# Gated attention with a two-level expert stage: the state's decay multiplication is issued by GpSimd instead of VectorE

## Chip, cores and metric

The kernel runs on one core of a Trainium2 chip. The metric is the device time of one execution in microseconds (us). TensorE multiplies matrices, VectorE (DVE in the profile) and ScalarE (ACT) do elementwise work, GpSimd (POOL) does a little elementwise work and issues DMAs, SyncE (SP) issues DMAs.

## What is computed

Three stages follow each other; the change lies in the first, an attention with a complex decay, over 768 positions, 4 batches, 8 heads of width 48:

```python
for t in range(S):
    new_re = ar * S_re - ai * S_im
    new_im = ar * S_im + ai * S_re
    kv = np.einsum('bhd,bhe->bhde', k[:, :, t], v[:, :, t])
    S_re, S_im = (new_re + kv, new_im)
    y[:, :, t] = np.einsum('bhd,bhde->bhe', q[:, :, t], S_re)
...
x = _moe_ref(x=x, **moe_kwargs)
return _moe2_ref(x=x, **moe2_kwargs)
```

The second stage gives each of 3072 tokens to one of 8 experts of capacity 384 in the order of the logits and runs the experts' two layers; the third skips some tokens, takes the best expert for the others and adds the weighted result.

## The kernel before

Attention is done by chunks of 128 positions: 6 chunks (c) by 4 batches (b) give 24 steps, s = 4c + b. The real and imaginary parts of the cumulative decay are folded into queries and keys, so that within a chunk there are scores (TensorE), a causal mask (VectorE, `mask`, L1170, two instructions a step), and rows of output (TensorE). Between chunks each batch carries a state of 96 x 8 x 48 values. `outer(s)` on TensorE (L789) forms the chunk's new keys by values in a PSUM bank; `add(s)` on VectorE (L1195, L1190 in the first chunk) adds the old state to it and writes the sum to `xs`; `update(s)` (L1203) multiplies `xs` by the decay of the whole chunk and writes `state[b]`, which `rows(s + 4)` on TensorE reads. There is one `xs`, so `add(s + 1)` waits for `state_ready`, that is, until `update(s)` has read it. `update(s)` also waits until `rows(s)` is done with the old state. The first chunk (s below 4) has no separate multiplication, the last (s from 20) none at all: 16 instructions, `update(4)` to `update(19)`.

Beside this run the "waves" of the next chunk: its magnitudes, logarithms, phases and levels (cumulative sums along the chunk, as VectorE scans), sines and cosines (ScalarE), products with queries and keys (VectorE L1154, L1123), and the copies that pack these products into the layout of the matmuls (DMAs: cosine parts by SyncE, sine parts by GpSimd, L351). The work is split in two halves g of the channels. VectorE's order is written out by hand: a generator gives the waves' instructions, and every step takes so many units of it between `mask`, `add` and `update`:

```python
first, second, third = ((4, 0, 4), (0, 4, 2), (0, 2, 2), (0, 4, 2))[s % B]
```

By its engine's queue, a step of VectorE is: `fill(first)`, in a chunk's first step `take_decay`; `mask` twice; `add(s - 1)`; `fill(second)`; `update(s - 1)`; `fill(third)`; `take_logits(s - 2)`. So step 4c has the phases of half 0 (L1075, L1079, scan L1083, L1086, L1089, L1091), step 4c + 1 those of half 1 and the two level scans (L1098), step 4c + 2 the products of half 0, step 4c + 3 the products of half 1, two halvings (L1107) and the ratios of the next chunk but one (L1138, L1139, L1066).

GpSimd's queue goes by chunks n, and chunk n of this loop is worked on during steps 4(n - 1) to 4n - 1: two `magnitude` additions (L336; each waits for `carried` of its half, written at the end of that half's phases), then per half two `pack_sines` (for a = 1 six DMAs, for a = 3 five, each behind its own product), so a burst of 11 DMAs per half, then two `log_steps` subtractions (L343). All engines run their queues in order, and a wait holds everything behind it.

Of the kernel before, what the change touches and what calls it, by code (L numbers as in the profile page):

```python
# [8 lines left out]
ALU = mybir.AluOpType  # L9
# [28 lines left out]
def build(nc, q, k, v, a_re, a_im, split, ends, w11, w12, sk2, g2, w21, w22, out, B, H, S, D):  # L38
    P = 128
    NC = S // P  # L40
# [7 lines left out]
    SD = 2 * D  # L48
    HD = 64
# [26 lines left out]
    with ctx:  # L76
        ev = Events(nc, ctx)
# [40 lines left out]
        def at(cols, dt=F32):  # L118
            n = cols if dt in (F32, I32) else (cols + 1) // 2
            piece = arena[:, off[0]:off[0] + n]  # L120
            off[0] += n
            assert off[0] <= ARENA, off[0]
            return piece if dt == F32 else piece.bitcast(dt)
# [7 lines left out]
        state = [at(H * HD) for _ in range(B)]  # L131
        xs = at(H * HD)
        decay = [at(H * B) for _ in range(2)]
# [50 lines left out]

        block = ctx.enter_context(nc.Block())

        def half(t, g):
            return t[:, g * HALF:(g + 1) * HALF]

        def by_tile(t, g):  # L190
            return half(t, g).rearrange("p (j t) -> p j t", t=P)
# [6 lines left out]
        STEPS = B * NC  # L198
        PACKS, SINES = 16 * 11, 16 * 11

        def blocks_of(n, g, a):

            src, dst, width, row, step = ((ep, queries, QW, 0, P + SD), (qn, queries, QW, D, P + SD),
                                          (en, keys, KW, 0, P), (kn, keys, KW, D, P))[a]
            to, tiles = dst[n % 2].rearrange("p (j w) -> p j w", w=width), by_tile(src, g)
            six, two = slice(6 * g, 6 * g + 6), slice(TILES + 2 * g, TILES + 2 * g + 2)
            thirty_two = tiles[SD:P, 0:4, :]
            blocks = []
            if step == P:
                blocks.append((to[row:row + 32, two, :].rearrange("p j (e t) -> p (j e) t", e=2), thirty_two))  # L210
            for e in range(2):
                cols = slice(e * step, e * step + P)
                if step != P:
                    blocks.append((to[row:row + 32, two, cols], thirty_two[:, e:4:2, :]))
                blocks.append((to[row:row + D, six, cols], tiles[e * D:(e + 1) * D, :, :]))
                blocks.append((to[row + 32:row + D, two, cols], tiles[SD + 16 * e:SD + 16 * e + 16, 4:6, :]))
            return blocks

        @block.sync
        def _(sp):  # L220
            def load_decays(n, g):
                cols = slice(g * HALF, (g + 1) * HALF)
                if n >= 1:
                    sp.wait_ge(ev("ratio_parts"), 2 * (2 * (n - 1) + g + 1))
                sp.dma_start(half(are, g), a_re[n, :, cols]).then_inc(ev(f"decays_in{g}"), 16)
                sp.dma_start(half(aim, g), a_im[n, :, cols]).then_inc(ev(f"decays_in{g}"), 16)
# [92 lines left out]
        def _(pool):  # L319
# [13 lines left out]
            def magnitude(n, g):  # L333
                pool.wait_ge(ev("squared"), 2 * (2 * (n - 1) + g + 1))
                pool.wait_ge(ev("carried"), 2 * (n - 1) + g + 1)
                pool.tensor_tensor(half(mg, g), half(mg, g), half(t1, g), ALU.add).then_inc(ev("mag2"), 1)  # L336

            def log_steps(n, g):

                pool.wait_ge(ev("tangent"), 2 * n + 2)  # L340
                pool.wait_ge(ev("halved"), 2 * n + g + 1)
                pool.wait_ge(ev("corrections"), 2 * n + g + 1)
                pool.tensor_tensor(half(t2, g), half(t2, g), half(t1, g), ALU.subtract).then_inc(ev("log_steps"), 1)  # L343

            def pack_sines(n, g, a):

                if n >= 2:
                    pool.wait_ge(ev("rows_ready"), B * (n - 1))
                pool.wait_ge(ev("products"), 4 * (2 * n + g) + a + 1)
                for dst, src in blocks_of(n, g, a):  # L350
                    pool.dma_start(dst, src).then_inc(ev(f"sines_packed{g}"), 16)  # L351

            for n in range(NC):
                if n + 1 < NC:
                    for g in range(2):
                        magnitude(n + 1, g)
                for g in range(2):
                    for a in (1, 3):
                        pack_sines(n, g, a)
                if n + 1 < NC:  # L360
                    for g in range(2):
                        log_steps(n + 1, g)

            link(pool.memset(onesb[:, :], 1.0))
            link(pool.memset(ustrict[:, :], 1.0))
# [42 lines left out]
            for n in range(E):  # L408
                p = n % 2
# [649 lines left out]
        def _(dve):  # L1059
# [105 lines left out]
            def mask(s, j):  # L1165

                dve.wait_ge(ev("scores"), 2 * s + j + 1)
                if s >= 2:
                    dve.wait_ge(ev("rows_ready"), s - 1)
                dve.tensor_tensor(masked_sb[s % 2][:, j * 512:(j + 1) * 512].rearrange("p (i e t) -> p i e t", i=2, e=2),  # L1170
                                  psum[:, 2 * j:2 * j + 2, :].rearrange("p i (u t) -> p i u t", t=P)[:, :, 0:4:3, :],
                                  ucum[:, :].unsqueeze(1).unsqueeze(1).broadcast_to([P, 2, 2, P]), ALU.mult)\
                   .then_inc(ev("masked"), 1)

            def take_decay(c):
                dve.wait_ge(ev("scores"), 2 * B * c + 1)
                dve.tensor_copy(decay[c % 2][0:SD, :], bank[0][0:SD, 2 * P - 32:2 * P]).then_inc(ev("decay_taken"), 1)

            def heads(t, d=HD):
                return t[0:SD, 0:H * HD].rearrange("p (h d) -> p h d", d=HD)[:, :, 0:d]  # L1180

            def spread(c, b, d=HD):
                return decay[c % 2].rearrange("p (h b) -> p h b", b=B)[0:SD, :, b].unsqueeze(2).broadcast_to([SD, H, d])

            def add(s):
                c, b = s // B, s % B
                dve.wait_ge(ev("outer_ready"), s + 1)
                if c == 0:
                    dve.wait_ge(ev("decay_taken"), 1)
                    dve.tensor_tensor(heads(state[b]), heads(bank[4]), spread(c, b), ALU.mult).then_inc(ev("summed"), 1)  # L1190
                    dve.wait_ge(ev("summed"), s + 1)
                    dve.sem_inc(ev("state_ready"), 1)
                else:
                    dve.wait_ge(ev("state_ready"), s)
                    dve.tensor_tensor(heads(xs, D), heads(bank[4], D), heads(state[b], D), ALU.add).then_inc(ev("summed"), 1)  # L1195

            def update(s):
                c, b = s // B, s % B
                if c >= 1:
                    dve.wait_ge(ev("summed"), s + 1)  # L1200
                    dve.wait_ge(ev("decay_taken"), c + 1)
                    dve.wait_ge(ev("rows_ready"), s + 1)
                    dve.tensor_tensor(heads(state[b], D), heads(xs, D), spread(c, b, D), ALU.mult).then_inc(ev("state_ready"), 1)  # L1203

            def take_logits(s):
                c, b = s // B, s % B
                n = b * NC + c
                dve.wait_ge(ev("x_taken"), s + 1)
                parts = x_rows[s % 2][:, :].rearrange("p (i w) -> p i w", w=XW)[:, :, SD:XW]
                dve.tensor_reduce(lg[:, n * E:(n + 1) * E], parts.rearrange("p i e -> p e i"), axis=AX.X, op=ALU.add)\  # L1210
                   .then_inc(ev("logits_taken"), 1)
# [18 lines left out]
            def fill(units):  # L1230
                for _ in range(units):
                    next(stream, None)

            for s in range(STEPS):
                first, second, third = ((4, 0, 4), (0, 4, 2), (0, 2, 2), (0, 4, 2))[s % B]
                if s == 0:
                    fill(2)
                if s < STEPS - B:
                    fill(first)
                if s % B == 0 and s < STEPS - B:  # L1240
                    take_decay(s // B)
                mask(s, 0)
                mask(s, 1)
                if 1 <= s <= STEPS - B:
                    add(s - 1)
                if s < STEPS - B:
                    fill(second)
                if 1 <= s <= STEPS - B:
                    update(s - 1)
                if s < STEPS - B:  # L1250
                    fill(third)
                if s >= 2:
                    take_logits(s - 2)
# [322 lines left out]
```

## Time and profile before

| | us |
|---|---|
| median of 3 runs | 928.43 |
| lowest, highest | 921.32, 928.86 |
| the profiled execution, its time | 915.32 |
| its span, first to last instruction | 913.3 |

In the page, busy time of each engine is given with its share of the span; a digit string shows it over 40 equal slices. In the timeline a line gives start, duration, engine, source line, operation and operand shapes, and in brackets the idle time before it with what ended it. Instructions of a kind that follow each other are merged (x2, x11), with the time from the first's start to the last's end. Attention takes the span's first 280 us.

### The profile page before, as it was taken

The page shows a single profiled execution, that of the slowest core. Times are in us where ns is not written, and L with a number is a line of the kernel's source. Part 1 is how long each engine was busy: PE and PEld are TensorE (multiplying, and loading weights), DVE is VectorE, ACT ScalarE, POOL GpSimd, SP SyncE. Part 2 cuts the span into 40 slices and gives each one's busy share as a digit, 9 for nine tenths or more (in the row PEclk, how much of TensorE's full clock was granted, in tenths as well). Part 3 has the DMA queues.
Part 4 walks back from the last instruction along what each step waited for, and adds up shares of the span by engine and source line. Part 5 has one row for each costly group of instructions (what it writes and reads, how often), then busy time and mean ns, then how long its engine had stood idle before and what let it go on. Part 6 is the DMA issues. An engine that isn't in the chain of part 4 may idle for free.

```text
span 913.3 us, 15007 instructions
## 1 busy us (share of the span) xinstructions
PE 749.9 (82%) x5481; PEld 560.9 (61%) x5481; DVE 456.0 (50%) x1201; ACT 314.9 (34%) x579; POOL 224.4 (25%) x284
## 2 busy tenths in 40 slices
PE   0077878989884289999999999999793999999994
PEld 0066767879773146665666566566462777777873
DVE  5989999999944736463646363632015000000000
ACT  9779788786611011211111111221120222222220
POOL 0455464645251010202020201033522000000000
PEclk9998998798997569999999999999796899999998
DMA  8183765748240303131313130453313899899870
GB/s 273 44 279 95 254 168 200 206 174 252 75 132 27 139 28 139 53 139 53 138 53 139 51 141 28 164 188 126 124 42 118 319 316 315 314 320 318 311 236 19
DMA packets 92394, 148.62 MB, mean 163 GB/s; under 512 B 21733, under 2 KB 69857, under 8 KB 91568
## 3 DMA queue, kind: packets, MB, share of 16 engines
q1 hardware_dynamic: 64576, 114.73, 36.9%
q0 software_dynamic: 11456, 24.03, 8.5%
q10 hardware_dynamic: 16304, 9.09, 3.4%
q8 instruction: 36, 0.59, 0.3%
q14 instruction: 22, 0.18, 0.1%
HBM read 112.58 MB, written 19.34 MB: 144 GB/s over the span
## 4 chain that ended last, share of the span: by engine, by line
PE 61%; DVE 23%; issue 6%; DMA 5%; ACT 2%; POOL 1%; SPq 1%; ACTq 0%; DVEq 0%; POOLq 0%
PE bank L890 15%; PE bank L903 14%; PE bank L1020 8%; PE bank L1030 8%; PE bank L843 5%; DMA arena<-sorted 4%; DVE arena L1083 2%; PE bank L777 2%; DVE arena L1123 2%; DVE arena L1170 2%; DVE arena L1154 2%; PE bank L927 2%; DVE arena L1098 1%; DVE arena L1075 1%; DVE arena L1089 1%
## 5 line engine op out<-in xcount | busy, mean ns | idle before, releaser
L890 PE MATMUL bank<-arena 128*128 128x384 f32 x384 | 147.1, 519 | 5.5 <-issue 5.5
L903 PE MATMUL bank<-arena 128*128 128x384 f32 x384 | 138.6, 496 | 0.0
L777 PE MATMUL bank<-arena 96*128 96x224 f32 (+1 forms) x384 | 87.8, 391 | 30.2 <-DVE arena L1170 16.2
L1020 PEld LDWEIGHTS bank<-arena 128*128 128x128 f32 x816 | 95.6, 195 | 6.0 <-issue 1.8
L777 PEld LDWEIGHTS bank<-arena 96*128 96x128 f32 x384 | 77.7, 221 | 34.8 <-issue 32.3
L1020 PE MATMUL bank<-arena 128*128 128x128 f32 x816 | 95.8, 278 | 1.4 <-issue 1.4
L1505 DVE SCALAR_TENSOR_TENSOR arena<-bank,arena 128x384 f32<-128x384 f32 x17 | 10.5, 617 | 172.1 <-PE bank L1030 172.1
L890 PEld LDWEIGHTS bank<-arena 128*128 128x128 f32 x384 | 69.2, 196 | 41.0 <-issue 9.6
L1030 PE MATMUL bank<-arena 128*128 128x384 f32 x272 | 93.4, 486 | 0.0
L903 PEld LDWEIGHTS bank<-arena 128*128 128x128 f32 x384 | 68.3, 191 | 34.9
L351 POOL DMA_DIRECT2D arena<-arena x132 | 73.3, 568 | 53.8 <-DVE arena L1123 45.6
L416 POOL DMA_INDIRECT arena<-rows,arena x24 | 24.9, 1036 | 222.5 <-DVE arena L1333 217.3
L639 ACT ACTIVATE arena<-bank 128x384 f32<-128x384 f32 x64 | 31.4, 491 | 137.3 <-PE bank L890 134.5
L1030 PEld LDWEIGHTS bank<-arena 128*128 128x128 f32 x272 | 49.1, 190 | 27.0
L702 ACT ACTIVATE arena<-bank 128x128 f32<-128x128 f32 x136 | 36.0, 277 | 84.2 <-PE bank L1020 84.2
L843 PEld LDWEIGHTS bank<-arena 128*15 128x15 bf16 x1344 | 36.4, 88 | 40.6 <-DVE arena L1349 32.8
L433 POOL DMA_INDIRECT out<-arena x17 | 16.7, 982 | 181.4 <-DVEq L1509 181.4
L843 PE MATMUL bank<-arena 128*15 128x8 bf16 x1344 | 42.1, 166 | 17.9 <-DVE arena L1349 17.8
L1355 DVE TENSOR_REDUCE arena<-bank 15x1 f32<-15x8 f32 x56 | 8.6, 154 | 80.0 <-PE bank L843 80.0
L753 PE MATMUL bank<-arena,ends_sb 128*96 128x12 f32 x20 | 2.8, 253 | 54.1 <-DMA arena<-arena 54.1
L336 POOL TENSOR_TENSOR arena<-arena 128x768 f32<-128x768 f32 x10 | 31.3, 3132 | 63.0 <-DVE arena L1091 63.0
L632 ACT COPY arena<-bank 128x384 f32<-128x384 f32 x24 | 11.5, 479 | 99.3 <-PE bank L879 93.2
(237 smaller groups left out, 1178.6 us busy)
## 6 DMA issues: line engine op xcount, KB each, us to landing
arena<-in_moe_w SPq DMA_DIRECT2D x50, 1536.0 KB, 7.4
arena<-arena POOLq DMA_DIRECT2D x48, 144.0 KB, 3.2
arena<-arena SPq DMA_DIRECT2D x46, 144.0 KB, 3.5
arena<-in_v SPq DMA_DIRECT2D x6, 1024.0 KB, 9.9
arena<-in_a_re SPq DMA_DIRECT2D x12, 384.0 KB, 4.0
arena<-in_a_im SPq DMA_DIRECT2D x12, 384.0 KB, 4.8
arena<-in_q SPq DMA_DIRECT2D x12, 384.0 KB, 6.5
arena<-in_k SPq DMA_DIRECT2D x12, 384.0 KB, 7.4
```

Of the source, the lines that this page charges most:

```text
L336: pool.tensor_tensor(half(mg, g), half(mg, g), half(t1, g), ALU.add).then_inc(ev("mag2"), 1)
L351: pool.dma_start(dst, src).then_inc(ev(f"sines_packed{g}"), 16)
L416: pool.indirect_dma_start(out=xe[p][:, t * DM:(t + 1) * DM], out_offset=None, in_=rows1, in_offset=bass.IndirectOffsetOnAxis(ap=toks_i[:, ...
L639: act.activation(hT[n % 2][:, f * CAP:(f + 1) * CAP], pP[f % 2][:, 0:CAP], ACT.Relu)\
L702: act.activation(hT[p][:, f * P:(f + 1) * P], slot_hidden[f % 4][:, 0:P], ACT.Relu).then_inc(ev("relu2"), 1)
L777: mm = pe.matmul(bank[i][:, to:to + width], keys[p][0:SD, j * KW + e * P:j * KW + (e + 1) * P], queries[p][0:SD, from_:from_ + width], sta ...
L843: mm = pe.matmul(search_bank[0:TH, counts_at:counts_at + E], cmp_[:, n * TH:(n + 1) * TH], co[:, n * E:(n + 1) * E], start=(n == 0), stop= ...
L890: mm = pe.matmul(pP[f % 2][:, 0:CAP], w1_sb[p][:, kt * FF + f * P:kt * FF + (f + 1) * P], xeT[p][:, kt * CAP:(kt + 1) * CAP], start=(kt == ...
L903: mm = pe.matmul((pY, pKV)[m % 2][:, 0:DM], hT[p][:, f * CAP + t * P:f * CAP + (t + 1) * P], w2_sb[p][:, f * DM:(f + 1) * DM], start=(f == ...
L927: mm = pe.matmul(pC[:, m * E2:(m + 1) * E2], xT[t][:, kt * P:(kt + 1) * P], g2_sb[:, kt * E2:(kt + 1) * E2], start=(kt == 0), stop=(kt == ...
L1020: mm = pe.matmul(slot_hidden[f % 4][:, 0:width], w1_sb[p][:, kt * FF + f * P:kt * FF + (f + 1) * P], xeT[p][:, kt * width:(kt + 1) * width ...
L1030: mm = pe.matmul((pY, pKV)[(p + t) % 2][:, 0:DM], hT[p][:, f * width + t * P:f * width + (t + 1) * P], w2_sb[p][:, f * DM:(f + 1) * DM], s ...
```

## The change

The function `update` moves from VectorE's block to GpSimd's, with its three waits. VectorE's step loses the call between `fill(second)` and `fill(third)`. In GpSimd's loop over chunks four places get a call: ahead of the magnitudes, behind them, and behind each half's burst of packing DMAs; the last one, `update(19)`, stands behind the loop. For n = 2 these are `update(4)` (the one ahead, 3, is empty), 5 and 6; for n = 3, 7, 8, 9 and 10; and so on. The helper views `heads` and `spread` move to the shared scope unchanged.

```diff
+            def update(s):
+                c, b = s // B, s % B
+                if B <= s < STEPS - B:
+                    pool.wait_ge(ev("summed"), s + 1)
+                    pool.wait_ge(ev("decay_taken"), c + 1)
+                    pool.wait_ge(ev("rows_ready"), s + 1)
+                    pool.tensor_tensor(heads(state[b], D), heads(xs, D), spread(c, b, D), ALU.mult).then_inc(ev("state_ready"), 1)
+
             for n in range(NC):
+                s = B * (n - 1)
+                update(s - 1)
                 if n + 1 < NC:
                     for g in range(2):
                         magnitude(n + 1, g)
+                update(s)
                 for g in range(2):
                     for a in (1, 3):
                         pack_sines(n, g, a)
+                    update(s + 1 + g)
                 if n + 1 < NC:
                     for g in range(2):
                         log_steps(n + 1, g)
+            update(B * (NC - 1) - 1)
...
-            def update(s):
-                c, b = s // B, s % B
-                if c >= 1:
-                    dve.wait_ge(ev("summed"), s + 1)
-                    dve.wait_ge(ev("decay_taken"), c + 1)
-                    dve.wait_ge(ev("rows_ready"), s + 1)
-                    dve.tensor_tensor(heads(state[b], D), heads(xs, D), spread(c, b, D), ALU.mult).then_inc(ev("state_ready"), 1)
...
                 if s < STEPS - B:
                     fill(second)
-                if 1 <= s <= STEPS - B:
-                    update(s - 1)
                 if s < STEPS - B:
                     fill(third)
```

VectorE's queue before, from the level scans of steps 5 to the sum of step 7 (L1098 level scans, L1170 masks, L1195 `add`, L1203 `update`, L1154 and L1123 products):

```order
L1203 TENSOR_TENSOR arena<-arena 96x8x48 [waits rows_ready,decay_taken,summed]
L1098 SCALAR_TENSOR_TENSOR arena<-arena 128x768 [waits log_steps] x2
...
L1195 TENSOR_TENSOR arena<-bank,arena 96x8x48 [waits state_ready,outer_ready]
L1115 COPY arena<-arena 128x3x2 [waits decayed]
L1154 TENSOR_TENSOR arena<-arena 128x768 [waits qk_in0,decayed,waves,at_end]
L1123 TENSOR_TENSOR arena<-arena 128x768 [waits scaled] x2
L1203 TENSOR_TENSOR arena<-arena 96x8x48 [waits rows_ready,decay_taken,summed]
L1154 TENSOR_TENSOR arena<-arena 128x768 [waits decayed]
```

And now, the same place (line numbers are those of the changed kernel: L1117 level scans, L1208 `add`, L1173 and L1142 products):

```order
L1117 SCALAR_TENSOR_TENSOR arena<-arena 128x768 [waits log_steps] x2
...
L1208 TENSOR_TENSOR arena<-bank,arena 96x8x48 [waits state_ready,outer_ready]
L1134 COPY arena<-arena 128x3x2 [waits decayed]
L1173 TENSOR_TENSOR arena<-arena 128x768 [waits qk_in0,decayed,waves,at_end]
L1142 TENSOR_TENSOR arena<-arena 128x768 [waits scaled] x2
L1173 TENSOR_TENSOR arena<-arena 128x768 [waits decayed]
```

The two multiplications are gone from between the phases and the scans and from between the products; the sum still waits for `state_ready`.

GpSimd's queue before, from the magnitudes during step 4 to the first DMA of the second half's burst (L336 magnitudes, L351 packing; the burst's other DMAs are left out):

```order
L336 TENSOR_TENSOR arena<-arena 128x768 [waits carried,squared] x2
L351 DMA arena<-arena 32x2x128 [waits products,rows_ready]
...
L351 DMA arena<-arena 32x512 [waits products,rows_ready]
...
L351 DMA arena<-arena 32x2x128 [waits products,rows_ready]
```

And now, for the chunk after it (steps 8 to 11: L349 log steps, L365 `update(7)`, L342 magnitudes, L365 `update(8)`, L357 the first burst, L365 `update(9)`, the second burst):

```order
L349 TENSOR_TENSOR arena<-arena 128x768 [waits corrections,halved,tangent] x2
L365 TENSOR_TENSOR arena<-arena 96x8x48 [waits rows_ready,decay_taken,summed]
L342 TENSOR_TENSOR arena<-arena 128x768 [waits carried,squared] x2
L365 TENSOR_TENSOR arena<-arena 96x8x48 [waits rows_ready,decay_taken,summed]
L357 DMA arena<-arena 32x2x128 [waits products,rows_ready]
...
L357 DMA arena<-arena 32x512 [waits products,rows_ready]
...
L365 TENSOR_TENSOR arena<-arena 96x8x48 [waits rows_ready,decay_taken,summed]
L357 DMA arena<-arena 32x2x128 [waits products,rows_ready]
```

Four multiplications per chunk now stand between GpSimd's other work, each behind what the queue holds ahead of it.

## Rows read from the trace of the kernel before

**Rows 1.** The page: busy time by engine with its share.
```profile
PE 749.9 (82%) x5481; PEld 560.9 (61%) x5481; DVE 456.0 (50%) x1201; ACT 314.9 (34%) x579; POOL 224.4 (25%) x284
```
**Rows 2.** Busy time in the stretch 60 to 254 us, chunks 0 to 4's steps.
```profile
core 0: us, PE busy (x) PEld busy (x) DVE busy (x) ACT busy (x) POOL busy (x), PEclk, DMA share, GB/s
60.00:254.00 194.00, 161.90 (x1386) 151.87 (x1384) 188.67 (x264) 150.02 (x211) 98.06 (x119) 0.90 0.60 184
```
**Rows 3.** Waits of VectorE in that stretch: total, times, longest.
```profile
DVE arena L1195 <- PE bank L789: 1.6, 1, 1.6
```
**Rows 4.** Durations of three lines, ns, min/median/max; first and last start.
```profile
L1203 DVE TENSOR_TENSOR arena<-arena x16: 545/551/556, 110.8 to 260.5; 96x384 f32<-96x384 f32 x16
...
L343 POOL TENSOR_TENSOR arena<-arena x10: 1794/1815/2163, 54.8 to 222.2; 128x768 f32<-128x768 f32 x10
...
L1075 DVE TENSOR_SCALAR arena<-arena x12: 547/694/2174, 22.5 to 230.2; 128x768 f32<-128x768 f32 x12
```
**Rows 5.** Timeline of VectorE, steps 5 to 7.
```profile
110.85 0.55 DVE L1203 TENSOR_TENSOR arena<-arena 96x384 f32<-96x384 f32 x1
111.32 3.39 DVE L1098 TENSOR_TENSOR_SCAN arena<-arena 128x768 f32<-128x768 bf16 x2
...
114.74 1.27 DVE L1170 TENSOR_TENSOR arena<-bank,ucum 128x512 f32<-128x512 f32 x2
115.93 0.54 DVE L1195 TENSOR_TENSOR arena<-bank,arena 96x384 f32<-96x384 f32 x1
...
123.83 0.54 DVE L1195 TENSOR_TENSOR arena<-bank,arena 96x384 f32<-96x384 f32 x1
```
**Rows 6.** Timeline of GpSimd, steps 5 to 19, the pieces used.
```profile
111.05 5.28 POOL L336 TENSOR_TENSOR arena<-arena 128x768 f32<-128x768 f32 x1 [4.35 <-DVE arena L1091]
120.01 6.07 POOL L351 DMA_DIRECT2D arena<-arena  x11 [3.67 <-DVE arena L1123]
127.91 6.07 POOL L351 DMA_DIRECT2D arena<-arena  x11 [1.83 <-DVE arena L1123]
137.27 3.94 POOL L343 TENSOR_TENSOR arena<-arena 128x768 f32<-128x768 f32 x2 [3.29 <-DVE arena L1066]
...
160.67 6.07 POOL L351 DMA_DIRECT2D arena<-arena  x11 [3.67 <-DVE arena L1123]
...
203.06 6.07 POOL L351 DMA_DIRECT2D arena<-arena  x11 [3.67 <-DVE arena L1123]
...
246.81 11.60 POOL L351 DMA_DIRECT2D arena<-arena  x21 [2.61 <-issue]
```
**Rows 7.** Timeline of VectorE at the start of step 8.
```profile
138.40 0.55 DVE L1195 TENSOR_TENSOR arena<-bank,arena 96x384 f32<-96x384 f32 x1
138.97 0.55 DVE L1203 TENSOR_TENSOR arena<-arena 96x384 f32<-96x384 f32 x1
139.45 2.17 DVE L1075 TENSOR_SCALAR arena<-arena 128x768 f32<-128x768 f32 x1
```
**Rows 8.** Timeline of the two engines in steps 1 and 4, without multiplications.
```profile
69.87 4.96 DVE L1098 TENSOR_TENSOR_SCAN arena<-arena 128x768 f32<-128x768 bf16 x2
70.11 3.12 POOL L336 TENSOR_TENSOR arena<-arena 128x768 f32<-128x768 f32 x1 [4.47 <-DVE arena L1091]
...
96.95 3.58 POOL L343 TENSOR_TENSOR arena<-arena 128x768 f32<-128x768 f32 x2 [2.75 <-DVE arena L1066]
```
**Rows 9.** Timeline of VectorE: the sums of steps 11, 15 and 19.
```profile
166.21 0.55 DVE L1195 TENSOR_TENSOR arena<-bank,arena 96x384 f32<-96x384 f32 x1 [1.64 <-PE bank L789]
...
206.94 0.55 DVE L1195 TENSOR_TENSOR arena<-bank,arena 96x384 f32<-96x384 f32 x1
...
247.46 0.55 DVE L1195 TENSOR_TENSOR arena<-bank,arena 96x384 f32<-96x384 f32 x1
```
**Rows 10.** GpSimd's DMAs on the page: issue to landing, last column.
```profile
arena<-arena POOLq DMA_DIRECT2D x48, 144.0 KB, 3.2
```
**Rows 11.** Timeline of TensorE in the last chunk: the scores of step 22.
```profile
264.91 1.97 PE L777 MATMUL bank<-arena 96*128 96x128 f32 x16
```

More of the change, by code:

```diff
@@ L185, in build, with heads, spread @@
         block = ctx.enter_context(nc.Block())
+        def heads(t, d=HD):
+            return t[0:SD, 0:H * HD].rearrange("p (h d) -> p h d", d=HD)[:, :, 0:d]
+        def spread(c, b, d=HD):
+            return decay[c % 2].rearrange("p (h b) -> p h b", b=B)[0:SD, :, b].unsqueeze(2).broadcast_to([SD, H, d])
         def half(t, g):
@@ L1177, in take_decay @@
                 dve.tensor_copy(decay[c % 2][0:SD, :], bank[0][0:SD, 2 * P - 32:2 * P]).then_inc(ev("decay_taken"), 1)
[L1179 to L1183, printed above, removed]
             def add(s):
```

## The prediction

> **What bounds the kernel now.** I read the page first: TensorE leads with 82% and VectorE has 50% [rows 1], but these are averages over three stages. The change touches the 16 multiplications that start from 110.8 to 260.5 us [rows 4], so I asked for the busy time of the steps around them, 60 to 254 us: of 194.0 us VectorE is busy 188.7 (97%), TensorE 161.9, ScalarE 150.0, GpSimd 98.1 [rows 2]. Then the waits: in all of it VectorE waits for another engine once, 1.6 us [rows 3]. So VectorE's queue sets the pace there: a microsecond taken out of it is a microsecond gained, and one put into it is lost. GpSimd is half idle, but its queue is in order, and what has to be read from its timeline is where that idle time lies.
>
> **What is removed.** Sixteen instructions of 0.55 us. They are pipelined, so what one takes from the queue is the distance to the next start: 110.85 to 111.32 [rows 5] and 138.97 to 139.45 [rows 7], 0.47 and 0.48 us. 16 x 0.47 = 7.5 us is the most that can be gained. The last two, update(18) and update(19), stand behind the last products, where VectorE has little left to do, so about 6.6 us lie on the path.
>
> **The price on GpSimd.** No row has this shape there. A 128x768 addition in SBUF takes 1.82 us on GpSimd (median of ten) [rows 4]; this one has 384 elements per partition, so 0.91 us by elements, and 1.82 us if the gaps between heads and the broadcast factor make it twice as dear per element. Below: if nearly all of its time lay beside other work, the cost to VectorE would be 0. I take u = 1.0 us, near the proportional value, and keep 0 and 1.82 for the range. The Trainium skill (GPSIMD Engine Reference, "3.1 Elementwise") gives 2.6 cycles an element for a two-input operation; at its 1.2 GHz that is an estimate of 0.83 us and would make the sum some 2 us smaller; the 1.82 us for 768 elements agrees roughly (1.66 us by the page).
>
> **Two engines, one port.** The rows show that operations of the two engines exclude each other. In step 1, where no multiplication is in the queue, two level scans take 4.96 us instead of 3.39 while a GpSimd addition stretches to 3.12 [rows 5, 8]: the addition waits for the first scan, runs 1.8, and the second scan waits for it. In step 8 L1075, 0.55 us at the least [rows 4], takes 2.17 beside two GpSimd subtractions [rows 6, 7]. The reverse: those two take 3.58 us undisturbed [rows 8], but 3.94 where update(7) starts at 138.97, just as the first ends (137.27 + 1.79 = 139.06): the waiting VectorE instruction gets in between, the second subtraction waits [rows 6, 7]. The masks, which read PSUM, are not slowed: 1.27 us while the addition of 111.05 to 116.33 runs its last 1.8 us [rows 5, 6]. The Trainium skill (SBUF — State Buffer, "Who interferes with whom") says it as a rule: a VectorE instruction with two SBUF inputs, or in a two-port mode, and a GpSimd one that reads SBUF block each other fully, whoever issues first. The trace agrees; by this rule an offloaded operation is not free, and without it the sum would be rival B below.
>
> **Term 1: sums behind a burst, +10.2 us.** There is one xs, so add(6) waits until update(5) has read it. update(5) now stands behind the first half's burst. That burst ends at 120.01 + 6.07 = 126.08, with u and 0.1 for two signals 127.2, but add(6) starts at 123.83 [rows 5, 6]: 3.4 us later than now. VectorE has nothing it may do meanwhile. The same for add(10): burst to 166.74, ready at 167.85, against 166.21, where 1.64 us of waiting for TensorE is already contained [rows 6, 9]: 1.65. For add(14): 209.13, 210.2 against 206.94: 3.3. For add(18): of the 21 DMAs from 246.81 ten belong to the first burst, 5.5 us, so 252.3, ready 253.4 against 247.46: 6.0 [rows 6, 9]. Here the end is set otherwise. The second burst begins 4.1 us behind the sum (123.83 to 127.91 [rows 5, 6]), at 257.5, ends at 263.6 and lands 3.2 us later [rows 10], at 266.8; the scores of step 22 that need it start at 264.91 now [rows 11]: 1.9 us. Together 3.4 + 1.65 + 3.3 + 1.9 = 10.2. These are differences of start to start, so the removed 0.47 is already in them.
>
> **Term 2: level scans, +3.3 us.** Now update(4) stands between carry and scans, and the magnitude addition of half 1 loses to both scans (5.28 us, the scans 3.39 [rows 5, 6]). With it gone, the place reads as in step 1 [rows 8]: the addition gets in behind the first scan, and the second is 4.96 - 3.39 = 1.57 late; less 0.47, +1.1 each in steps 5, 9 and 13. update(4), 8 and 12 follow the addition (111.05 + 3.12 = 114.2), wait for the second scan (to 115.8) and then run beside the masks until 116.8; add(5), at 115.93 + 1.1 = 117.0, is not held. If the addition still lost to both scans (to 114.2), it would end at 116.1, update(4) at 117.1, and add(5) would start 1.2 late all the same.
>
> **Term 3: behind the log steps, +2.0 us.** update(7) follows them on GpSimd, ready at once. Without it VectorE's L1075 gets the port at 139.06, is done near 139.6, the second subtraction runs to 141.4, where L1075 ends at 141.62 now [rows 7]; then update(7) slips in ahead of the phase scan, which waits up to u. 1.0 less the 0.25 gained and some 0.25 of signal latency there anyway: +0.5. So for update(7), 11 and 15; update(16), with no magnitudes left ahead of it, falls among step 17's phases: u - 0.47 = +0.5. Four times.
>
> **Term 4: behind the second burst, +1.5 us.** update(6), 10 and 14 run about 10.2 + 1 us behind their sum, add(7) comes 14.6 behind it (123.83 to 138.40 [rows 5, 7]), so no wait, but VectorE is then in two-input SBUF work: u - 0.47 = +0.5, three times. update(18) and update(19): 0.
>
> TensorE reads the states four steps later and isn't held. The burst's DMAs and SyncE's move with the products. The log steps wait for ratios 13 us behind the sum, GpSimd is free after 11.2.
>
> Sum: 10.2 + 3.3 + 2.0 + 1.5 = 17.0 us. On the profiled execution (915.32, span 913.3) that is 932.3. It was 13.1 us below the median of the runs; the difference lies in the execution, not in the kernel, so I set the sum on the median: 928.43 + 17.0 = 945.4.
>
> **Rivals.** A, faster: the waits for state_ready don't bite, because GpSimd's bursts start early enough, and the multiplications fit into its idle time: up to 6.6 us less, 921.8. It takes the burst to end, with u, ahead of the next sum, 3.4 us earlier than in rows 5 and 6; it decides once the burst takes under 2.7 us instead of 6.07. Only the half-idle GpSimd speaks for it. B, dependency alone: term 1 stands, but port exclusion costs nothing, because the other multiplications meet masks or waits; then ten updates (4, 6, 7, 8, 10, 11, 12, 14, 15, 16) give 4.7 us back: 10.2 - 4.7 = +5.5, 933.9. The 2.17 and 4.96 us speak against it. C, dear multiplication: u = 1.82. It counts in some 14 places (three in each of terms 1 and 4, four in term 3, three sums behind update(4), 8 and 12, one at the end): 14 x 0.82 = 11.5 more, 956.9.
>
> **Chances.** Forecast (935 to 952) 0.62; C, and what lies above, 0.18; B 0.15; A 0.05. A measurement tells about 1% (9 us) from no change. Faster by over 1% needs more than A's full gain: 0.02. Within 1% are the rest of A and most of B: 0.15. Slower: 0.83. The range takes in B and C nearly whole: 933 to 959, as the base itself differs by 7 us between runs.
>
> **What would show it.** Right: in VectorE's waits four new ones of the sum on GpSimd's multiplication, 3 to 6 us each, 15 to 18 us in total; level scans of 4.96 us in steps 5, 9 and 13; attention ending near 297 us instead of 280; the rest unchanged. Wrong: the multiplication far from 1.0 us; bursts that start earlier against the sums; waits of the sum under 2 us; scans at 3.39; or an end of attention at 275 to 285.

## The result and the profile after

| | before | changed |
|---|---|---|
| median, us | 927.16 (921.32 to 928.86, 4 runs) | 939.79 (937.65 to 941.42, 4 runs) |
| ratio, 95% interval | | 1.0167 (1.0126 to 1.0208) |
| profiled execution, its time / span | 915.32 / 913.3 | 939.07 / 937.0 |
| start of `add(3)` to the end of attention | 182.1 | 198.2 |

The changed kernel is slower by 1.7% by the ratio (the medians are 1.4% apart), where 1.8% was forecast. The last line is the stretch in which the change works: from `add(3)` at 98.08 (97.42 after) to the end of attention's last instruction on VectorE, the reduction that ends at 280.20 (295.58 after). It grew by 16.0 us (182.12 to 198.16); 17.0 was the sum.

VectorE's waits from 60 us to the end of attention, in the changed kernel (line and releaser, then us in total, times, longest), answer to [rows 3]:

```profile
DVE arena L1208 <- POOL arena L365: 18.9, 5, 6.2
...
DVE arena L1189 <- PE bank L796: 3.8, 8, 1.4
```

The row left out between them is the last chunk's reductions waiting for ScalarE. The sum (L1208) now waits five times for the multiplication on GpSimd (L365), which it never did before. The multiplication itself, min/median/max in ns, and the busy time by stretch, as in [rows 2]:

```profile
L365 POOL TENSOR_TENSOR arena<-arena x16: 837/856/2297, 113.5 to 277.7; 96x384 f32<-96x384 f32 x16
```
```profile
core 0: us, PE busy (x) PEld busy (x) DVE busy (x) ACT busy (x) POOL busy (x), PEclk, DMA share, GB/s
...
60.00:254.00 194.00, 157.71 (x1266) 147.66 (x1265) 178.57 (x233) 145.48 (x203) 100.10 (x117) 0.85 0.56 173
254.00:297.00 43.00, 36.13 (x359) 33.50 (x357) 19.98 (x38) 9.92 (x19) 21.93 (x57) 0.87 0.42 114
```

VectorE, busy 188.7 of the 194.0 us before, is busy 178.6 and starts 233 instructions in them instead of 264; 15 of the 31 fewer are those moved away, the others come later. TensorE's granted clock in these 194 us is 0.85, where it was 0.90; whether VectorE's waits brought it down isn't shown. The timeline of VectorE in the changed kernel, the places that answer to [rows 5, 7 and 9]:

```profile
110.16 4.97 DVE L1117 TENSOR_TENSOR_SCAN arena<-arena 128x768 f32<-128x768 bf16 x2
...
116.35 0.54 DVE L1208 TENSOR_TENSOR arena<-bank,arena 96x384 f32<-96x384 f32 x1
...
127.48 0.55 DVE L1208 TENSOR_TENSOR arena<-bank,arena 96x384 f32<-96x384 f32 x1 [3.63 <-POOL arena L365]
...
136.65 1.49 DVE L1085 SCALAR_TENSOR_TENSOR arena<-arena 128x768 f32<-128x768 f32 x1
138.06 1.59 DVE L1157 TENSOR_TENSOR arena<-arena 128x768 f32<-128x768 f32 x1
...
143.04 0.54 DVE L1208 TENSOR_TENSOR arena<-bank,arena 96x384 f32<-96x384 f32 x1
143.50 0.55 DVE L1094 TENSOR_SCALAR arena<-arena 128x768 f32<-128x768 f32 x1
144.08 1.66 DVE L1098 TENSOR_TENSOR arena<-arena 128x6 f32<-128x6 f32 x1
145.78 2.36 DVE L1102 TENSOR_TENSOR_SCAN arena<-arena 128x768 f32<-128x768 bf16 x1
...
173.33 0.55 DVE L1208 TENSOR_TENSOR arena<-bank,arena 96x384 f32<-96x384 f32 x1 [3.62 <-POOL arena L365]
...
218.97 0.55 DVE L1208 TENSOR_TENSOR arena<-bank,arena 96x384 f32<-96x384 f32 x1 [3.63 <-POOL arena L365]
...
229.03 1.81 DVE L1157 TENSOR_TENSOR arena<-arena 128x768 f32<-128x768 f32 x1
...
234.31 0.69 DVE L1189 TENSOR_TENSOR arena<-bank,ucum 128x512 f32<-128x512 f32 x1 [0.92 <-PE bank L796]
234.92 0.54 DVE L1208 TENSOR_TENSOR arena<-bank,arena 96x384 f32<-96x384 f32 x1
235.38 1.40 DVE L1094 TENSOR_SCALAR arena<-arena 128x768 f32<-128x768 f32 x1
236.82 0.69 DVE L1098 TENSOR_TENSOR arena<-arena 128x6 f32<-128x6 f32 x1
237.54 1.76 DVE L1102 TENSOR_TENSOR_SCAN arena<-arena 128x768 f32<-128x768 bf16 x1
...
265.92 0.55 DVE L1208 TENSOR_TENSOR arena<-bank,arena 96x384 f32<-96x384 f32 x1 [6.25 <-POOL arena L365]
...
277.06 0.55 DVE L1208 TENSOR_TENSOR arena<-bank,arena 96x384 f32<-96x384 f32 x1 [1.79 <-POOL arena L365]
```

And GpSimd, against [rows 6]:

```profile
110.39 3.12 POOL L342 TENSOR_TENSOR arena<-arena 128x768 f32<-128x768 f32 x1 [4.35 <-DVE arena L1110]
113.47 2.30 POOL L365 TENSOR_TENSOR arena<-arena 96x384 f32<-96x384 f32 x1
120.41 6.09 POOL L357 DMA_DIRECT2D arena<-arena  x11 [4.65 <-DVE arena L1142]
126.52 0.85 POOL L365 TENSOR_TENSOR arena<-arena 96x384 f32<-96x384 f32 x1
...
137.65 1.19 POOL L365 TENSOR_TENSOR arena<-arena 96x384 f32<-96x384 f32 x1
...
145.68 0.84 POOL L365 TENSOR_TENSOR arena<-arena 96x384 f32<-96x384 f32 x1
...
229.16 0.85 POOL L365 TENSOR_TENSOR arena<-arena 96x384 f32<-96x384 f32 x1
```

Read together: the first half's burst of packing DMAs ends at 126.50, the multiplication ends at 127.37, the sum starts at 127.48 after idling 3.63 us. The level scans take 4.97 us where [rows 5] has 3.39. The multiplication that follows the second burst (137.65) falls on the ratios, which take 1.49 and 1.59 us instead of 0.96 and 0.95. The one behind the log steps (145.68) holds the phase scan for 0.6 us (2.36 instead of 1.76).

The stages behind attention took 633.1 us before and 641.4 after (span less attention's end). Most of this 8.3 us is not the change's, as the other profiles below show; a few us of it they can't exclude.

### The profile page after: what moved, and what is told of

Same layout as the page of the kernel before. It is cut to its first block, busy times and chain, and to the rows that moved or that the text cites. A ratio compares the mean times of both kernels' runs of the same rounds, so it can differ in the third digit from the quotient of the medians.

```text
span 937.0 us, 15007 instructions
## 1 busy us (share of the span) xinstructions
PE 760.6 (81%) x5481; PEld 570.0 (61%) x5481; DVE 457.7 (49%) x1185; ACT 315.3 (34%) x579; POOL 236.8 (25%) x300
## 4 chain that ended last, share of the span: by engine, by line
PE 63%; DVE 20%; issue 6%; DMA 5%; POOL 4%; ACT 1%; ACTq 0%; DVEq 0%; POOLq 0%
PE bank L909 15%; PE bank L922 14%; PE bank L1039 8%; PE bank L1049 8%; PE bank L862 5%; DMA arena<-sorted 4%; PE bank L796 3%; POOL arena L357 3%; DVE arena L1102 2%; DVE arena L1117 2%; DVE arena L1142 2%; PE bank L946 2%; DVE arena L1189 1%; PE bank L898 1%; PE bank L885 1%
## 5 line engine op out<-in xcount | busy, mean ns | idle before, releaser
L796 PE MATMUL bank<-arena 96*128 96x224 f32 (+1 forms) x384 | 93.8, 410 | 26.1 <-DVE arena L1189 22.4
L796 PEld LDWEIGHTS bank<-arena 96*128 96x128 f32 x384 | 82.8, 234 | 31.8 <-issue 28.1
L357 POOL DMA_DIRECT2D arena<-arena x132 | 73.5, 569 | 59.0 <-DVE arena L1142 56.3
L1142 DVE TENSOR_TENSOR arena<-arena 128x768 f32<-128x768 f32 x48 | 43.9, 955 | 0.8
```

The source lines that it names most:

```text
L796: mm = pe.matmul(bank[i][:, to:to + width], keys[p][0:SD, j * KW + e * P:j * KW + (e + 1) * P], queries[p][0:SD, from_:from_ + width], sta ...
L1142: dve.tensor_tensor(half(dst, g), half(src, g), half(wave, g), ALU.mult).then_inc(ev("products"), 1)
```

## The experiments

The measure that tells these kernels apart is the stretch from the start of `add(3)` to the end of attention. Two profiles of the kernel before give it as 182.1 and 181.6 us, two of the kernel of others_only as 185.6 and 184.2, so that a difference under some 1.5 us between two kernels says nothing. The comparisons of time are with the kernel before on the same chip (median 920.98 us for early, two_xs, burst_only and others_only, 922.9 for others_again and fitted). Where one run was made, only the profile is used: the kernel before itself took 916.30 and 924.89 us there.

| kernel | stretch, us | against 182.1 | ratio of times, 95% interval |
|---|---|---|---|
| changed | 198.2 | +16.0 | 1.0167 (1.0126 to 1.0208) |
| early | 188.7 | +6.5 | 1.0087 (1.0049 to 1.0125) |
| two_xs | 188.3 | +6.2 | 1.0085 (1.0051 to 1.0119) |
| burst_only | 195.0 | +12.8 | 1.0169 (1.0118 to 1.022) |
| others_only | 185.6 | +3.5 | 1.005 (1.0015 to 1.0085) |
| others_again | 184.2 | +2.1 | 1.0044 (1.0021 to 1.0066) |
| not_behind_mags | 195.2 | +13.1 | one run |
| dummy | 200.8 | +18.7 | one run |
| write_only | 195.0 | +12.9 | one run |
| fitted | 177.8 | -4.3 | 0.9967 (0.9937 to 0.9996) |
| before_again | 181.6 | -0.5 | one run |

### Ahead of the burst instead of behind it

```diff
                 for g in range(2):
+                    update(s + 1 + g)
                     for a in (1, 3):
                         pack_sines(n, g, a)
-                    update(s + 1 + g)
```

> All 16 multiplications stay on GpSimd, but the two per chunk that stood behind a burst of packing copies stand ahead of it. Theory (the sum waits on a multiplication queued behind a burst): VectorE's four waits of 3.6 to 6.2 us disappear, the level scans stay at 4.97 us, attention ends near 285 us instead of 295.4 in the changed kernel (280.2 before), and the time is some 10 us under the changed kernel's, 0.5% over before. Rival (the cost is GpSimd's work itself, wherever it is queued): attention still ends at 294 to 296 us and the time is the changed kernel's.

Attention ended at 287.27, having begun its step 4 at 98.62 (1.2 us later than in the changed kernel). All of VectorE's waits from 60 to 260 us in this kernel:

```profile
DVE arena L1208 <- PE bank L808: 0.7, 1, 0.7
```

and GpSimd's timeline beside it, which shows why:

```profile
118.18 0.84 POOL L365 TENSOR_TENSOR arena<-arena 96x384 f32<-96x384 f32 x1 [1.20 <-DVE arena L1208]
122.31 6.09 POOL L357 DMA_DIRECT2D arena<-arena  x11 [3.29 <-DVE arena L1142]
```

No sum waits for GpSimd any more, with all 16 multiplications still there and every engine doing the same work: 9.5 us of the 16.0 were the order of two lines of code. The multiplications now fall among the products instead, which is part of the 6.5 us that are left. The scans stayed at 4.97 us in all three chunks. The end of attention is 2.3 us later than expected, 1.2 of them from its later start. The time is 0.9% over before, where 0.5% was expected; by the stretch it is 6.5 us (0.7%).

### Two buffers for the sum

```diff
-        xs = at(H * HD)
+        xs = [at(H * HD) for _ in range(2)]
...
-                    dve.wait_ge(ev("state_ready"), s)
-                    dve.tensor_tensor(heads(xs, D), heads(bank[4], D), heads(state[b], D), ALU.add).then_inc(ev("summed"), 1)
+                    dve.wait_ge(ev("state_ready"), s - 1)
+                    dve.tensor_tensor(heads(xs[s % 2], D), heads(bank[4], D), heads(state[b], D), ALU.add).then_inc(ev("summed"), 1)
```

> The changed kernel with two buffers for the sum, used in turn, so that a sum waits for the multiplication before the last only. Queue orders are the changed kernel's. Theory (the one buffer makes the wait): no wait of the sum on GpSimd over 0.5 us, attention ends near 286 us. Rival (TensorE or the next rows need the multiplied state at that point): the wait reappears at TensorE's rows or at the masks and attention ends at 292 us or later.

Attention ended at 285.96. VectorE's waits from 60 to 260 us:

```profile
DVE arena L1208 <- PE bank L808: 1.6, 2, 1.4
```

The queues are the changed kernel's and the multiplication still comes behind the burst, but nobody waits for it: it is the single buffer that turned its lateness into time, and neither TensorE's rows nor the masks needed the state earlier. What the multiplication then costs is visible where it falls (126.76, among the products):

```profile
125.91 3.00 DVE L1142 TENSOR_TENSOR arena<-arena 128x768 f32<-128x768 f32 x2
```

The multiplication's record is 1.33 us long here, and the two products take 1.83 us elsewhere. So the dependency is one cost, the collision another, and two_xs keeps the second.

### Half of the change, and the other half

A function `on_pool(s)` decides which engine takes a multiplication; VectorE's are in their old place. In burst_only it is `s % B in (1, 2)`, in others_only `s % B in (0, 3)`.

> Only the multiplications of batches 1 and 2 (5, 6, 9, 10, ...), those behind the bursts, are on GpSimd; those of batches 0 and 3 are back on VectorE. Theory (terms 1 and 4 alone): waits of 3 to 6 us as in the changed kernel, level scans 3.39 us again, attention ends near 293.5 us (13 to 14 us over before). Rival (the parts only cost together): under 288 us.

Attention ended at 292.62 and the stretch grew by 12.8 us, with the five waits, in the same places (us in total, times, longest):

```profile
DVE arena L1211 <- POOL arena L368: 19.0, 5, 6.4
```

> Only the multiplications of batches 0 and 3 (4, 7, 8, 11, ...) are on GpSimd; those behind the bursts are back on VectorE. Theory (terms 2 and 3 alone, as measured in the changed kernel: +3.2 and -1.0): no wait of the sum on GpSimd, scans 4.97 us, attention ends near 282.5 us, the time within 0.4% of before. Rival (GpSimd's work costs by the piece, half of the 15.9 us): 288 us.

Attention ended at 283.86 and the stretch grew by 3.5; the scans took 4.97 to 4.98 us, and no wait was for GpSimd:

```profile
DVE arena L1211 <- PE bank L811: 2.8, 2, 1.8
DVE arena L1192 <- PE bank L799: 0.6, 2, 0.4
```

The second profile of the same kernel:

> The kernel of others_only once more, beside fitted on one chip: batches 0 and 3 on GpSimd, no multiplication behind a burst. Attention ends 2 to 3.5 us later than before; time 0.3 to 0.5% over before.

gave +2.1 for the stretch and 1.0044 for the time. Half of the multiplications cost 12.8 us, the other half 2.1 to 3.5: together 15.0 to 16.3, against 16.0, so the parts add up, and the price hangs on where each stands, not on their number. The times are too rough to show this sum: burst_only alone has the ratio of the changed kernel.

The 2.1 to 3.5 us are not all collisions. Both profiles of this kernel contain a 1.81 us wait of `add(18)` for TensorE, whose granted clock was 0.57 and 0.61 from 242 to 254 us (1.00 in the kernel before); from 248 us on it was 0.50, the lower of its two levels, 1.2 GHz. The scores of that step, 16 matmuls, took 6.31 us in both, 3.27 in the kernel before. TensorE had stood idle for 3.38 us ahead of them, and 2.86 us in the kernel before, where the clock stayed at 1.00. Why it fell in the one and not in the other stays open.

### Who gets in between the scans

> The changed kernel with the multiplications 4, 8 and 12, those behind the magnitudes, back on VectorE between phases and level scans. Theory (taking that instruction away let GpSimd's addition get in between the two scans): scans 3.39 us again and GpSimd's addition 5.28, sum to sum in steps 5 to 6 is 9.97 us instead of 11.05, attention ends 3.2 us earlier than in the changed kernel. Rival (the burst waits simply grow by what the scans gave back, since GpSimd is late there): attention ends where the changed kernel's does.

`on_pool(s)` is `s % B != 0 or s == 16` here. This puts back on VectorE the three multiplications that stood between phases and level scans. VectorE's timeline, then GpSimd's:

```profile
111.02 0.56 DVE L1219 TENSOR_TENSOR arena<-arena 96x384 f32<-96x384 f32 x1
111.49 3.40 DVE L1120 TENSOR_TENSOR_SCAN arena<-arena 128x768 f32<-128x768 bf16 x2
```
```profile
111.22 5.28 POOL L345 TENSOR_TENSOR arena<-arena 128x768 f32<-128x768 f32 x1 [4.35 <-DVE arena L1113]
```

Scans 3.40 us, sum to sum 9.97 to 9.98, and the stretch 3.0 us shorter than the changed kernel's (198.2 to 195.2). To see whether it is VectorE's instruction in that place or the multiplication in GpSimd's queue that decides, one kernel has both:

```diff
                     fill(second)
+                if s % B == 1 and B < s < STEPS - B:
+                    if s > 5:
+                        dve.wait_ge(ev("spared"), s // B - 1)
+                    dve.wait_ge(ev("summed"), s)
+                    dve.tensor_tensor(heads(spare, D), heads(xs, D), spread(s // B, 0, D), ALU.mult).then_inc(ev("spared"), 1)
```

The next sum also waits for `spared`, and `spare` is a new buffer.

> The changed kernel, and in steps 5, 9, 13 and 17 VectorE does a multiplication of the same shape into a spare buffer between the phases and the level scans (extra work, nothing is left out). If a two-input instruction in that place decides who gets between the scans: scans 3.39 us, GpSimd's addition 5.28, its multiplication of 0.85 only then, and the next sum waits about 1 us for it; sum to sum near 11.2 us, as with the long scans. Rival (the place of the multiplication in GpSimd's queue decides): scans stay at 4.97 and the distance grows to 11.5.

VectorE, then GpSimd:

```profile
110.84 3.39 DVE L1118 TENSOR_TENSOR_SCAN arena<-arena 128x768 f32<-128x768 bf16 x2
...
116.78 0.55 DVE L1211 TENSOR_TENSOR arena<-bank,arena 96x384 f32<-96x384 f32 x1 [1.25 <-POOL arena L366]
```
```profile
110.61 5.24 POOL L343 TENSOR_TENSOR arena<-arena 128x768 f32<-128x768 f32 x1 [4.36 <-DVE arena L1111]
115.81 0.83 POOL L366 TENSOR_TENSOR arena<-arena 96x384 f32<-96x384 f32 x1
```

The scans are short again, so it is VectorE's instruction that decides. The sum waits 1.25 us instead, as the multiplication on GpSimd (L366) comes only behind the addition; sum to sum is 11.27 to 11.29 us in all three chunks. The instruction that the change took off VectorE had, beside its own work, kept GpSimd's addition out from between the scans.

### GpSimd writes without reading

```diff
-                    pool.tensor_tensor(heads(state[b], D), heads(xs, D), spread(c, b, D), ALU.mult).then_inc(ev("state_ready"), 1)
+                    pool.memset(heads(state[b], D), 0.0).then_inc(ev("state_ready"), 1)
```

This kernel leaves out the multiplication: the carried state is zero, and the later stages work on other numbers. Only attention's timeline is used.

> The changed kernel with GpSimd writing zeros to the state instead of multiplying: same waits, same queue places, no SBUF read by GpSimd in these 16 instructions; the state and with it the output and the later stages' work are another, only attention's timeline counts. Theory (two-input instructions of VectorE are held by GpSimd's reads): the ratios of steps 7, 11 and 15 take 0.95 us each instead of up to 1.8, sum to sum from step 7 to 8 is 14.1 us instead of 15.3; the waits behind the bursts stay at 3.2 to 3.4 us, shorter only by the cheaper instruction. Rival (writes hold VectorE too): the ratios are stretched by the write's duration, near 0.4 us.

The ratios of step 7 on VectorE, and GpSimd at that time:

```profile
138.61 0.96 DVE L1085 SCALAR_TENSOR_TENSOR arena<-arena 128x768 f32<-128x768 f32 x1
139.48 0.95 DVE L1157 TENSOR_TENSOR arena<-arena 128x768 f32<-128x768 f32 x1
```
```profile
139.59 0.44 POOL L365 MEMSET arena<- 96x384 f32 x1
```

GpSimd's write of 0.44 us in the middle of a two-input instruction does not lengthen it; the multiplication in the same queue place made it 1.59. Sum to sum from step 7 to 8 was 14.06 us in three chunks of three, the old 14.57 less the instruction removed. The phase scan behind the log steps took its 1.76 us again beside a write of 0.41 us. The first three waits behind the bursts stayed, 3.15 to 3.17 us. So the collision goes with GpSimd's reads, as far as a `memset` can stand for a write; no other kind of write was tried.

### The later stages

> The kernel before, unchanged, for a second profile. The stages behind attention took 633 us in the first one and 641 in the changed kernel's. If that is chance of an execution: it differs here by some us from 633 while attention ends at 280 to 281. If the change does something to the later stages: 633 again.

Attention ended at 279.21 and the later stages took 635.2 us, 2.1 more than in the first profile, which by itself tells little. Over the eleven profiles of kernels that compute the same they took 633.1 to 643.1 us: 634.1 in not_behind_mags, where attention ended at 293.44, and 638.8 and 643.1 in the two profiles of one kernel. So from one execution to another they move by 4 us and more, and a later end of attention need not lengthen them. But the two profiles of the kernel before are the least and the third of the eleven, and the nine others average 639.1, so a share of a few us that belongs to the change is not excluded. The times don't ask for one: the interval of each ratio above contains what the stretch alone would make of it. Of the 23.7 us between the two first spans 16.0 lie in the stretch, 8.3 behind it, and 0.7 come off ahead of it.

### A placement that pays

From the parts: keep on VectorE what shields the scans (4, 8, 12) and what has no free place (6, 10, 14, 17), let 7, 11 and 15 stand behind the log steps and 16, 18 and 19 where the changed kernel has them, and put 5, 9 and 13 in the middle of the burst, so that they run while VectorE masks scores out of PSUM.

```diff
+        def on_pool(s):
+            return s in (5, 9, 13) or s % B == 3 or s in (16, 18)
...
-                for dst, src in blocks_of(n, g, a):
+                for i, (dst, src) in enumerate(blocks_of(n, g, a)):
+                    if i == 4 and between is not None and between <= 13:
+                        update(between)
                     pool.dma_start(dst, src).then_inc(ev(f"sines_packed{g}"), 16)
...
-                        pack_sines(n, g, a)
-                    update(s + 1 + g)
+                        pack_sines(n, g, a, s + 1 if g == 0 and a == 1 else None)
+                    if g == 1 or s + 1 > 13:
+                        update(s + 1 + g)
```

> GpSimd keeps ten of the multiplications: 5, 9 and 13 behind the fourth DMA of the first half's burst, so that they fall beside the masks of the next step, which read PSUM; 7, 11, 15 behind the log steps as in the changed kernel; 16, 18 and 19. VectorE keeps 4, 8, 12, 6, 10, 14 and 17. Theory (placement beside PSUM reads is free): no wait of a sum on GpSimd, scans 3.39 us, sum to sum in steps 6 to 7 is 7.4 us instead of 7.9, attention ends 2 to 3 us earlier than before; the time 0.2 to 0.3% under before, hardly to be told. Rival (every multiplication on GpSimd costs about what it saves): attention ends within 1 us of before.

GpSimd, then VectorE:

```profile
119.52 2.21 POOL L362 DMA_DIRECT2D arena<-arena  x4 [3.68 <-DVE arena L1148]
121.75 0.86 POOL L370 TENSOR_TENSOR arena<-arena 96x384 f32<-96x384 f32 x1
```
```profile
121.68 1.27 DVE L1195 TENSOR_TENSOR arena<-bank,ucum 128x512 f32<-128x512 f32 x2
122.88 0.54 DVE L1214 TENSOR_TENSOR arena<-bank,arena 96x384 f32<-96x384 f32 x1
```

The multiplication lies wholly beside the two masks, which take their usual 1.27 us, and the sum follows without a wait: 7.43 us behind the last one, against 7.90 with the multiplication on VectorE. Step 14 to 15 has 7.43 too; step 10 to 11 has 8.46, with 0.67 us of waiting for TensorE in it. Twelve runs against 23 of the kernel before give 0.9967 (0.9937 to 0.9996), median 920.03 against 922.9. It is the only changed kernel here under the kernel before; the gain is small, and the interval comes close to 1. Of the 4.3 us by which the stretch is shorter, 0.7 lie between `add(3)` and `add(4)`, ahead of the first moved multiplication, and are not its doing. What is left is 3.6 us against the first profile of before and 3.0 against the second; 0.33% of the time is 3.0 us too. There is still one wait for GpSimd, 2.23 us of the sum of step 20 behind the last burst.

## Why the prediction was right

The order of reading carried it: the share of busy time pointed at TensorE, the stretch of the change showed VectorE without a wait, and the question left was what GpSimd's queue holds ahead of each multiplication. Distances between the starts of two sums, before and after, give each term by itself, apart from TensorE's waits, which differ from profile to profile. The path and the largest term were right. That the sum came within 1 us of the 16.0 measured is partly luck: term 3 was some 2 us too high, and terms 1 and 4 were too low.

- **Price of the multiplication.** Taken 1.0 us, measured 0.84 to 0.86 where nothing disturbs it. The sum starts 0.11 us behind the multiplication's end (127.37 to 127.48), as the 0.1 for two signals, for which no row stood, had it. The proportional 0.91 was nearer; 8 runs of 48 elements and a broadcast factor cost nothing extra. The Trainium skill's figure (GPSIMD Engine Reference, "3.1 Elementwise"), 0.83 us by estimate, fits.
- **Term 1, sums behind a burst: 10.2 forecast, 10.7 measured.** add(5) to add(6) 7.90 to 11.13, +3.2 (3.4 forecast); add(9) to add(10) 9.61 to 11.14, +1.5 (1.65); add(13) to add(14) 7.95 to 11.13, +3.2 (3.3); add(17) to add(18) 7.88 to 13.76, +5.9 (6.0). The tail gave back 3.1 of the last, so +2.8 instead of 1.9. I had followed only the scores that need the second burst; the fifth wait (1.79 us of `add(19)` for update(18) behind that burst), for which I had booked nothing, stands in the same place. The four waits that were forecast come to 17.1 us, inside the 15 to 18; with the fifth they are 18.9. The +1.5 at add(10) hangs on the first profile, where that sum waits 1.64 us for TensorE: in before_again the distance is 7.90, and the cost would be 3.2.
- **Term 2, level scans: 3.3 forecast, 3.2 measured** (9.97 to 11.05, 9.97 to 11.04, 9.98 to 11.07). The scans took 4.97 to 4.98 us where 4.96 was read off step 1. The alternative in which the next sum would be 1.2 us late anyway is what the dummy showed: 1.3 (9.97 to 11.27).
- **Term 3, behind the log steps: +2.0 forecast, -1.0 measured, so the sign was wrong.** Sum to sum 8.23 to 8.11, 8.23 to 8.19, 8.23 to 7.40, and 9.83 to 9.84. In the first two the sequence came as described: L1094 gets the port between the two subtractions (0.55 and 0.63), the carry addition L1098 waits for the second (1.66), the scan for the multiplication. But both sizes were off. Before, the scan started 3.46 us behind the sum (138.40 to 141.86), now 2.74 (143.04 to 145.78): 0.72 gained, where I had booked 0.25. And the scan waited 0.6 us, not 0.75. In the third the step began 0.92 us late behind TensorE, so the subtractions and the multiplication were further ahead of it, and the scan took its plain 1.76: most of the -0.83 there is the other side of that wait and not the multiplication's. update(16) held the carry addition for 0.5 us, what the removed instruction had taken. In others_again, which has these four multiplications on GpSimd and no such wait, the four places are 8.20, 8.19, 8.21 and 9.84: the term is -0.1, nothing.
- **Term 4, behind the second burst: +1.5 forecast, 3.0 measured** (14.57 to 15.56, 15.25 and 15.95). 0.22 and 0.92 us of that are waits for TensorE; without them it is 0.8, 0.7 and 0.5, together 1.9. burst_only has 15.26 three times, 0.7 each. The multiplication lengthened two instructions of VectorE, by 0.53 and 0.64, in the first two chunks, more than its own 0.85, and one by 0.86 in the third (1.81 at 229.03). The sign was right, the size was not; terms 3 and 4 together were 3.5 forecast and 2.0 measured, and 2.0 again from others_again and burst_only, where TensorE doesn't disturb them.
- **The rivals.** A needed the bursts to end before the sums; they ended at 126.50 against a sum due near 123.9, and the time went up. B, with its free collisions, is refuted by write_only, by the stretched ratios and by the stretch (16.0 us more, 5.5 in B), though its half, the dependency alone, is the larger part: taking it away gives 9.5 (early) to 9.9 us (two_xs). C fell with u = 0.85.
- **The place of the sum.** 945.4 was the sum on a median of 928.43; measured 939.79 on 927.16, 12.6 us more. The ratio's interval is 11.7 to 19.3 us, and the sum lies in it. Attention ended at 295.58, near the 297 forecast; that the rest is unchanged is shown only to a few us.

## What to carry to other kernels

Idle time of an in-order engine is only free where its queue reaches the work in time: before moving an operation, take from the timeline the end of what will be queued ahead of it and the start of what waits for it. When the operation's input buffer is single, the producer of the next value is a waiter too, and a second buffer or a place ahead of the burst takes most of the cost away (9.5 to 9.9 of 16.0 us here). In this kernel a multiplication of 0.85 us on GpSimd lengthened VectorE's instructions with SBUF inputs by 0.5 to 1.2 us in all, and masks that read PSUM not at all (1.27 us both ways). So move the operation beside the latter, and see what the removed one had kept apart.

## What was not expected of the hardware

- A GpSimd addition that became ready behind a short copy got in after the first of two VectorE scans (4.96 to 4.99 us for the pair, in all places where such an addition stands and no two-input instruction is ahead). With a two-input instruction of 0.55 us started ahead of the scans it stayed out until both had ended (scans 3.39 to 3.40, the addition 5.24 to 5.29 us), though its record begins before the first scan's: 110.61 against 110.84. The Trainium skill (SBUF — State Buffer, "Who interferes with whom") says that whoever issues first gets the shared ports; from the records that would be GpSimd here, and the measurement goes the other way. Whether the record's start or the rule is off can't be seen in these runs.
- One multiplication on GpSimd, recorded with 1.19 us, lengthened two neighbouring VectorE instructions by 1.17 us together, more than the 0.85 it takes alone. In the third chunk it took 0.85 us and lengthened one by 0.86. What decides between the two stays open.
- GpSimd writing without reading (0.44 us) did not lengthen VectorE's two-input instruction at all (0.95 us with and without it).
- The later stages, which compute the same, took 633 to 643 us over eleven profiles, at granted clocks of 0.91 to 0.93 over the span: more than the gain of the best version.
